# Separate semaphores for the values, and one more probability copy of four on ScalarE, in an attention and experts kernel

### What is the reference?

```python
scores = scale * np.matmul(q, k.transpose(0, 1, 3, 2)) + bias
a = np.exp(np.where(keep, scores, -1e9) - max)        # global or local columns
x = (a / a.sum(-1)) @ v                               # (1536, 512) over all heads
e_idx = np.argmax(x @ w_gate, axis=1)
out[mask] = gate_w * eom * (np.maximum(x[mask] @ w1[e], 0.0) @ w2[e])   # per expert
y = ((out @ w_a) * (out @ w_b)) @ w_out
```

### Which lines change?

The values of each buffer count on a semaphore of their own. The first score product of a tile waits for queries and keys, and the first value product of a tile waits for the values. Of the four copies of transposed probabilities in a tile, ScalarE makes the first three and VectorE the last; before, ScalarE made the first and third.

```diff
-        s_qk = [sem("tile_loaded0"), sem("tile_loaded1")]
+        s_qk = [sem("queries_loaded0"), sem("queries_loaded1")]
+        s_v = [sem("values_loaded0"), sem("values_loaded1")]
...
-                sp.dma_start(v_win[GLOB:P, par, :], v_d[b, bass.ds(i * P, PREV)]).then_inc(s, 16)
-                sp.dma_start(v_own[:, par, :], v_d[b, bass.ds(i * P + PREV, P)]).then_inc(s, 16)
+                sp.dma_start(v_win[GLOB:P, par, :], v_d[b, bass.ds(i * P, PREV)]).then_inc(s_v[par], 16)
+                sp.dma_start(v_own[:, par, :], v_d[b, bass.ds(i * P + PREV, P)]).then_inc(s_v[par], 16)
...
-            pool.wait_ge(s_qk[0], 96)
+            pool.wait_ge(s_qk[0], 48)
+            pool.wait_ge(s_v[0], 48)
...
-                            pe.wait_ge(s_qk[par], 64 * it + 64 + 32 * (b + 1))
+                            pe.wait_ge(s_qk[par], 32 * it + 32 + 16 * (b + 1))
...
                     for jw in valued(j):
                         if there(jw, first, tail):
                             c, par = jw % PAIRS, (jw // PAIRS) % 2
+                            if c == 0:
+                                pe.wait_ge(s_v[par], 32 * (it + jw // BODY) + 32 + 16 * (b if start and jw < 0 else b + 1))
...
                     for jw in turned(j):
-                        if jw % 2 == 0 and there(jw, first, tail):
+                        if jw % PAIRS != 3 and there(jw, first, tail):
                             w = BODY * it + jw
                             act.wait_ge(s_pT, w + 1)
                             if not first or jw >= 2:
                                 act.wait_ge(s_pv, w - 1)
-                            nc.scalar.activation(probT[:, 0, :], probT_ps[0][:], ACT.Copy).then_inc(s_pc[0], 1)
+                            nc.scalar.activation(probT[:, jw % 2, :], probT_ps[jw % 2][:],
+                                                 ACT.Copy).then_inc(s_pc[jw % 2], 1)
...
                     for jw in turned(j):
-                        if jw % 2 and there(jw, first, tail):
+                        if jw % PAIRS == 3 and there(jw, first, tail):
```

More of the change, by code:

```diff
@@ L348, in load_tile @@
                 if glob:
-                    sp.dma_start(v_win[0:GLOB, par, :], v_d[b, PREV:PREV + GLOB]).then_inc(s, 16)
-                sp.dma_start(v_win[GLOB:P, par, :], v_d[b, bass.ds(i * P, PREV)]).then_inc(s, 16)
-                sp.dma_start(v_own[:, par, :], v_d[b, bass.ds(i * P + PREV, P)]).then_inc(s, 16)
+                    sp.dma_start(v_win[0:GLOB, par, :], v_d[b, PREV:PREV + GLOB]).then_inc(s_v[par], 16)
+                sp.dma_start(v_win[GLOB:P, par, :], v_d[b, bass.ds(i * P, PREV)]).then_inc(s_v[par], 16)
+                sp.dma_start(v_own[:, par, :], v_d[b, bass.ds(i * P + PREV, P)]).then_inc(s_v[par], 16)
             def fill_slot(s):
```

### What does the profiler show before the change?

One profiled execution on the slowest core, in us unless ns is written; L12 is line 12 of the kernel. 1 busy time (PEld: TensorE's weight loads), 2 busy tenths in 40 slices (PEclk: granted clock), 3 DMA queues, 4 the chain that ended last, 5 costly groups with the idle time before them and its releaser, 6 DMA issues.

```text
span 661.0 us, 11258 instructions
## 1 busy us (share of the span) xinstructions
PE 628.0 (95%) x3421; PEld 513.5 (78%) x3422; DVE 282.5 (43%) x667; ACT 259.7 (39%) x489; POOL 89.1 (13%) x183
## 2 busy tenths in 40 slices
PE   8888988878999999999999999999999999999995
PEld 7666666676888888888787888888888888888883
DVE  6587888845445535545535511112111112211110
ACT  2576677606556556556635411114111114111112
POOL 3023423420010000000300500003100002000002
PEclk9999999988999999999999999999999999999998
DMA  7648876468476476476760400002100001000001
GB/s 220 203 139 227 240 208 199 134 224 286 160 233 234 170 241 232 162 252 224 283 225 33 128 0 1 1 0 81 47 0 0 0 0 64 0 0 0 0 0 63
DMA packets 37016, 81.18 MB, mean 123 GB/s; under 512 B 2944, under 2 KB 14336, under 8 KB 36608
## 3 DMA queue, kind: packets, MB, share of 16 engines
q0 software_dynamic: 12704, 52.46, 22.9%
q1 hardware_dynamic: 23712, 27.39, 14.2%
q10 hardware_dynamic: 576, 1.05, 0.5%
HBM read 65.37 MB, written 15.51 MB: 122 GB/s over the span
## 4 chain that ended last, share of the span: by engine, by line
PE 77%; DMA 7%; DVE 6%; issue 5%; ACT 2%; DVEq 1%; POOL 1%; SPq 1%; POOLq 0%; ACTq 0%
PE wide L672 13%; PE wide L674 13%; PE wide L673 13%; PE bank L672 8%; PE bank L674 8%; PE bank L673 8%; PE bank L589 3%; DMA v_own<-v_in 2%; DVE score L1040 2%; PE wide L572 2%; DMA slot_x<-x_sorted 2%; DMA raw<-wout_in 2%; PE wide L639 1%; PE wide L700 1%; PE bank L612 1%
## 5 line engine op out<-in xcount | busy, mean ns | idle before, releaser
L672 PE MATMUL wide<-ffn_xT,wbuf 128*128 128x512 f32 x288 | 112.0, 389 | 0.0
L673 PE MATMUL wide<-ffn_xT,wbuf 128*128 128x512 f32 x288 | 112.0, 389 | 0.0
L674 PE MATMUL wide<-ffn_xT,wbuf 128*128 128x512 f32 x288 | 112.0, 389 | 0.0
L1206 DVE TENSOR_TENSOR prod<-wide,a_sb 128x512 f32<-128x512 f32 x36 | 24.9, 691 | 194.1 <-ACT a_sb L900 194.1
L900 ACT ACTIVATE a_sb<-wide 128x512 f32<-128x512 f32 x36 | 21.5, 597 | 195.3 <-PE wide L674 195.3
L1160 DVE TENSOR_TENSOR wbuf<-raw,wbuf 128x2048 f32 (+1 forms) x36 | 80.9, 2289 | 33.4 <-ACT wbuf L829 33.4
L829 ACT ACTIVATE wbuf<-raw 128x2048 f32 (+1 forms) x36 | 66.9, 1907 | 14.1 <-issue 7.8
L673 PEld LDWEIGHTS wide<-ffn_xT,wbuf 128*128 128x128 f32 x288 | 54.1, 188 | 11.3
L672 PEld LDWEIGHTS wide<-ffn_xT,wbuf 128*128 128x128 f32 x288 | 54.1, 188 | 11.2
L674 PEld LDWEIGHTS wide<-ffn_xT,wbuf 128*128 128x128 f32 x288 | 54.1, 188 | 11.2
L800 ACT ACTIVATE prob<-score,negmax 128x256 f32<-128x256 f32 x96 | 47.8, 500 | 34.9 <-DVE negmax L1040 34.5
(11 more groups left out here) (168 smaller groups left out, 1015.2 us busy)
## 6 DMA issues: line engine op xcount, KB each, us to landing
raw<-w_in POOLq DMA_DIRECT2D x13, 2048.0 KB, 9.9
raw<-w_in POOLq DMA_DIRECT2D x12, 512.0 KB, 5.0
raw<-wab_in POOLq DMA_DIRECT2D x3, 2048.0 KB, 9.2
k_sb<-k_in SPq DMA_DIRECT2D x12, 448.0 KB, 5.7
slot_x<-x_sorted SPq DMA_DIRECT2D x17, 257.0 KB, 2.7
y_sorted<-slot_y SPq DMA_DIRECT2D x16, 257.0 KB, 6.1
q_sb<-q_in SPq DMA_DIRECT2D x12, 256.0 KB, 4.6
v_own<-v_in SPq DMA_DIRECT2D x12, 256.0 KB, 3.0
```

What stands on the lines that cost most here:

```text
L672: nc.tensor.matmul(out, left[0], right[0], start=first, stop=False)
L673: nc.tensor.matmul(out, left[0], right[1], start=False, stop=False)
L674: return nc.tensor.matmul(out, left[1], right[0], start=False, stop=last)
L1206: V.tensor_tensor(prod[:, f % 2, :], ab_ps[f % 2][1], a_sb[:], ALU.mult).then_inc(s_g, 1)
```

### How fast was the old version?

| what | before |
|---|---|
| median of three executions | 663.74 us |
| profiled execution: its time, its span | 662.79 us, 661.0 us |
| TensorE busy | 628.0 us (95%) |
| VectorE busy | 282.5 us (43%) |
| ScalarE busy | 259.7 us (39%) |
| TensorE, VectorE, ScalarE busy, 70 to 80 us | 9.30, 8.32, 7.01 us of 10 |
| granted TensorE clock, mean | 0.988 |

### What did the forecast say?

The prediction took VectorE and TensorE to take turns in the attention stage, roughly the first 132 us, and TensorE alone to bound the later stage. 3.8 + 0.5 - 1.0 = 3.3 us off 663.7 gave 660.4 us, within 656 to 664.5.

### Faster or slower?

Change in run time: -0.82%.

The changed kernel took 658.54 us (median of eight executions, 656.92 to 660.27), against 662.93 us for the kernel before in the same comparison (660.3 to 667.11). The medians differ by 4.4 us. The ratio of the executions is 0.9918, with a 95% interval of 0.9892 to 0.9943: about 5.4 us less, and by the interval 3.8 to 7.2 us.

The account below looks back on a forecast made before the run.

Parts of the forecast that it names:

- The values: Attention stage, a tile's score matmuls: TensorE's five waits for the tile's values, 3.8 us in sum, would be given back.
- That nothing takes the place of this wait: Score matmuls at tile starts: queries and keys, asked for before the tile ahead ends, should cause no new wait; no size.
- The moved copy: Second pair's copy, in TensorE's logit step: twelve copies of 688 ns leave VectorE, little comes back; gain 0.5 us.
- The added waits: TensorE, ahead of the value products: twelve more waits at 0.05 to 0.1 us each; charge 1 us.
- That the later stages keep the gain: Behind the attention stage: the 3.3 us should be kept, since TensorE alone bounds the later stage.
- The feared loss: ScalarE's second copy delays every tile's exponentials 0.6 us, twelve times; added waits take 0.3 us each; near 670 us.

### Why was the prediction right, and which terms of its sum were mis-sized?

The main cause of the outcome is that the first score product of a tile no longer waits for the tile's values. With the values' semaphores alone, and the copies as they were, the kernel took 658.03 us against 664.84 us before, a ratio of 0.9906 (0.9880 to 0.9932). With the copies alone, where a tile's first product still waited, it took 664.15 us, 0.9985 (0.9962 to 1.0007). In the traces of two kernels that differ only in these semaphores the attention stage took 124.53 us with the waits and 117.90 us without them.

The forecast was 660.4 us, within 656 to 664.5, as a gain of 3.8 us from the values, 0.5 us from the copies and a charge of 1.0 us for added waits, 3.3 us in sum. The kernel took 658.54 us, 4.4 us less by medians and 5.4 us by the ratio of 0.9918. Side, range and mechanism were right. Of the three sizes the largest was clearly too small, and of the other two nothing shows. The range also held the time before, 662.93 us, so that lying inside it says little by itself; the mechanism rests on the kernels that change one part alone.

- **The values, forecast 3.8 us: under-sized.** They brought 6.2 us, by the ratio with the values alone, and by its interval 4.5 to 8.0 us. The 3.8 us were the waits of one profiled execution. In the trace of the kernel with only its copies changed, where the same wait was left in place, they were 6.2 us in seven places. The second half of a tile's values took between 2.7 and 5.6 us to land within the one trace before, so the size of these waits can differ from execution to execution; that this, and not the moved copy, made 6.2 us of 3.8 is likely but not shown, since no kernel was traced twice with the waits in it. The traced execution of the kernel before lost 1.56 us more, in a tile that ran at a granted clock of 0.63 and 0.52 right behind a wait of 1.38 us. The prediction had no term for this, and it was seen in one execution only.
- **That nothing takes the place of this wait: right.** In the trace after, no score product waits for a load. Queries and keys are there, and the values, whose second half landed 2.8 to 5.7 us after its issue, are never waited for by the products that read them. The Trainium skill, DMA: Bandwidth & Descriptors, section Rules for kernel authors, advises to issue a transfer early and wait on its semaphore late. By that rule the wait belongs at the value product, a tile later, and the trace agrees with 3.8 us of waiting before and none after.
- **The moved copy, forecast 0.5 us: rightly small, and for the right reason.** VectorE lost twelve copies of 0.69 us, 8.3 us of work, and no gain shows; a gain of 0.5 us is too small for the intervals to exclude. The moved copy lay in the step in which VectorE waits for TensorE's logits. That wait grew from 4.8 us to 10.1 us in all, with the copies alone as with the whole change, and stayed at 4.8 us with the values alone: 5.3 of the 8.3 us came back there as waiting. The prediction let VectorE idle from the end of the copy, at 88.01, to the logits, at 88.85; its row marks 0.52 us of idleness, and other short operations fill the rest, which does not change the argument. What decides is the place: with the fourth copy of each tile on ScalarE in place of the second, and the same number of copies per engine, the kernel took 655.57 us where the changed kernel took 659.35 us on the same chip; 2.7 us of this difference is seen in the traces of the attention stage. That copy, with three short routing operations behind it, had kept VectorE from a finished score product: in the step read, VectorE took it up 0.66 us after its end, and 0.30 us without the copy. The Trainium skill, Perfetto Trace Analysis, section Optimization Strategy, says to find the gaps on the engine that one optimizes, within the stretch in question, and what they wait for. The trace agrees: TensorE's gap before a tile's first score product named the value load, 3.8 us in all, and removing that wait brought the gain.
- **The added waits, forecast to cost 1.0 us: they cost nothing that shows.** This size, 0.05 to 0.1 us for each of twelve, came from no row. The weight loads of the value products stood 7.3 us in 22 places without a wait that the profile names, both with the added waits and in the kernel that has the moved copy but not the waits. A charge as small as 1 us was not measured by itself.
- **That the later stages keep the gain: right.** From the last logits to the end of the span it was 527.7 us before and 527.8 us after. So close an agreement is luck: in four more traced executions, of kernels that are the same in these stages, it was 528.6 to 530.3 us.
- **The feared loss, a second copy that delays the exponentials: it did not come.** ScalarE still idled 1.16 us before the next tile's exponentials in the step shown, where it had idled 2.34 us.

The copies' own worth is not measured closely: by the interval they lie between a gain of 2.5 us and a loss of 0.5 us. What is shown is that they are not the source of the gain: with the moved copy the attention stage took 117.90 and 117.88 us in two traces, and 117.56 us with the values alone.

### What carries over to other kernels?

Where one semaphore counts several loads, its first reader waits for the last of them: give each reader its own, and take the gain from the waits at that reader, knowing that one trace may not show their usual size: here it was 3.8 us in one trace and 6.2 us in another. Before work is moved off a busy engine, look at what that engine does right behind it: if it waits there for another engine, the time comes back as waiting. Here a copy taken from such a step brought nothing that could be measured, and in its place a copy of another step brought 3.8 us by medians.

### What was not expected of the hardware?

TensorE's granted clock fell to 0.63 and then 0.52 between 30 and 34 us in one execution of the kernel before, the latter near its lower level of 1.2 GHz. TensorE had been busy 0.62 us of the 2 us ahead of it, with a wait of 1.38 us at their end. In the execution with only the copies changed, waits of 1.60 and 1.44 us were followed by a granted clock of 1.00, and TensorE had been busy only 0.40 and 0.57 us of the 2 us ahead of their ends. So neither a wait of that length nor so little work ahead brings the fall by itself. What does was not tried, and how often it happens is open.
